# Key sums with the features as stationary operand, and expert steps with all transposes behind both products

**Trace summary.** The page is one execution under the profiler, slowest core; times in us unless marked ns, Lnnn a source line. Parts: engine busy times, 40 slices in busy tenths (PEclk is TensorE's granted clock), DMA queues, the critical chain, the costliest instruction groups (busy, mean ns, idle before and its releaser), DMA issues. The chain is left out here.

```text
span 1448.4 us, 35152 instructions
## 1 busy us (share of the span) xinstructions
PE 1406.9 (97%) x10822; PEld 1201.7 (83%) x10822; DVE 773.3 (53%) x1395; ACT 595.5 (41%) x1044; POOL 514.5 (36%) x574
## 2 busy tenths in 40 slices
PE   7999999999899999999999999789999999999997
PEld 6999999999778888888888888668888888888886
DVE  4888888898865233244533234556223454344352
ACT  5888887888414222232422223313112233223231
POOL 3445554555542323332432333542222222222221
PEclk9999999999999999999999999899999999999999
DMA  5544444448344111133322122443211442343211
GB/s 131 121 109 104 113 102 106 109 121 227 108 161 161 38 37 46 41 93 88 116 83 38 45 40 93 98 146 129 77 45 49 148 161 95 104 152 103 95 43 36
DMA packets 180856, 141.67 MB, mean 98 GB/s; under 512 B 131131, under 2 KB 149947, under 8 KB 180160
## 3 DMA queue, kind: packets, MB, share of 16 engines
q1 hardware_dynamic: 156976, 92.43, 22.5%
q0 software_dynamic: 19936, 46.42, 11.4%
q10 hardware_dynamic: 3760, 0.33, 0.2%
HBM read 105.92 MB, written 32.67 MB: 96 GB/s over the span
## 5 line engine op out<-in xcount | busy, mean ns | idle before, releaser
L1774 PE MATMUL bank<-wts,hh 128*128 (+1 forms) x1280 | 326.8, 397 | 1.3 <-ACT hh L882 1.0
L1774 PEld LDWEIGHTS bank<-wts,hh 128*128 128x128 f32 x1280 | 235.1, 189 | 55.0 <-issue 9.2
L1757 PE MATMUL bank<-wts,xh 128*128 (+1 forms) x640 | 260.8, 407 | 10.9 <-issue 6.6
L882 ACT ACTIVATE hh<-bank 128x512 fp32r<-128x512 f32 x160 | 87.0, 595 | 428.5 <-PE bank L1804 428.4
L1759 PE MATMUL bank<-wts,xl 128*128 (+1 forms) x640 | 253.0, 395 | 0.0
L1758 PE MATMUL bank<-wts,xh 128*128 (+1 forms) x640 | 252.1, 394 | 0.0
L1382 DVE TENSOR_SCALAR ys<-bank,pair 128x512 f32<-128x512 f32 x80 | 60.0, 751 | 288.1 <-PE bank L1774 288.0
L1774 PE MATMUL bank<-wts,hl 128*128 (+1 forms) x640 | 171.8, 390 | 0.0
L1372 DVE TENSOR_SCALAR hid<-bank 128x512 f32<-128x512 f32 x80 | 55.2, 690 | 205.7 <-PE bank L1759 205.2
L661 POOL DMA_INDIRECT out<-ys,pair x40 | 40.6, 1016 | 324.2 <-DVE ys L1382 296.4
L661 POOL DMA_INDIRECT x_tokens<-ys,pair x43 | 43.7, 1016 | 315.5 <-DVE ys L1382 301.7
(11 more groups left out here) (297 smaller groups left out, 2335.8 us busy)
## 6 DMA issues: line engine op xcount, KB each, us to landing
raw<-in_moe_w SPq DMA_DIRECT2D x52, 1024.0 KB, 7.8
ks<-in_k SPq DMA_DIRECT2D x64, 128.0 KB, 3.0
qs<-in_q SPq DMA_DIRECT2D x64, 128.0 KB, 3.7
vs<-in_v SPq DMA_DIRECT2D x64, 128.0 KB
x_tokens<-xo SPq DMA_DIRECT2D x32, 256.0 KB, 2.7
wts<-raw POOLq DMA_DIRECT2D x4, 1024.0 KB, 9.3
xin<-x_tokens,pair POOLq DMA_INDIRECT x86, 4.2
bins<-pair,idx POOLq DMA_INDIRECT x83, 4.0
```

The source lines that it names most:

```text
L882: eng.activation(hh[:, half * 4:half * 4 + 4, :].rearrange("p a n -> p (a n)"), src[:, :], ACT.Copy).then_inc(s_hh, 1)
L1757: eng.matmul(dst[:, :], xh[:, c, :], wh, start=c == 0, stop=False)
L1774: last = eng.matmul(b_y[:, :], h_[:, c, :], wts[:, bass.ds(p_, 1), s_, at:at + D], start=c + m + s_ == 0, stop=c + m == FC)
```

**Timings so far.**

- median of 3 runs: 1446.77 us
- profiled execution, its own time: 1450.22 us
- its span in the profile: 1448.4 us
- PE busy: 1406.9 us (97%)
- PE weight load (PEld) busy: 1201.7 us (83%)
- DVE busy: 773.3 us (53%)
- ACT busy: 595.5 us (41%)
- POOL busy: 514.5 us (36%)
- mean granted TensorE clock: 0.988

**Task.**

```python
batch, n_heads, seq, head_dim, d_feat = 8, 8, 576, 64, 128
def phi(x):
    proj = x @ w_phi
    proj = proj - max(abs(proj), axis=-1)
    return concatenate([exp(proj), exp(-proj)], axis=-1)
q_p, k_p = phi(q), phi(k)
kv = einsum('bhsf,bhsd->bhfd', k_p, v); z = sum(k_p, axis=2)
x = (einsum('bhsf,bhfd->bhsd', q_p, kv) / (q_p . z + 1e-06)).reshape(4608, 512)
# each of two layers, N, D, E, F = 4608, 512, 8, 1024:
e = argmax(x @ w_gate (+ modality_bias[modality_id] in layer 1), axis=1)
x = gate_weight * (relu(x @ w1[e]) @ w2[e])      # layer 2 also times sigmoid(x @ w_output_gate)[e]
```

**Modification.** Attention: kh, kl, vh and vl are gone. The sums over keys are float32 products with 64 features of kp as stationary operand and v with its column of ones, 65 columns, as moving operand; features come out on partitions, so nothing is spread. The shared tile takes part for both heads with all 128 rows, against v tiles in which the other head's rows are zero. The sums are copied straight into the operand of the numerator, and once more (kvc) to be transposed on TensorE, copied (kvt) and multiplied by a block-diagonal arrangement of the gate weights (wgd), 16 columns a product. v has four places in memory (two tiles for the shared rows each), with semaphores of its own; a spare tile keeps the other addresses where they were. Experts: step n does the first product of tile n, then the second of tile n-1, then the transposes: x of tile n+1, hidden of tile n, output of tile n-1. The first product takes its two terms with xh first and waits for xl behind them; the orders on ScalarE and VectorE follow.

```diff
-            kp = sb("kp", [P, 9, 2 * FEAT], c=a)
-            kh = sb("kh", [P, 9, 2 * FEAT], f32r, c=a)
-            kl = sb("kl", [P, 9, 2 * FEAT], f32r, c=a)
-            vh = sb("vh", [P, 9, VP], f32r, c=a)
-            vl = sb("vl", [P, 9, DH], f32r, c=a)
-            kvt = sb("kvt", [VW, 4 * FEAT], c=a)
+            kp = sb("kp", [P, 2, CT, 2 * FEAT], c=a)
+            vs = [sb("vs0", [P, 10, VW], c=a)]
+            sb("apart", [P, ROOM], c=a)
+            kvc = sb("kvc", [P, 2 * P], c=a)
+            kvt = sb("kvt", [P, 2 * FEAT], c=a)
             kvs = sb("kvs", [P, 2, 2, NW], c=a)
-            msel = sb("msel", [VW, H, XW], c=a)
+            wgd = sb("wgd", [P, PPB, 2, E], c=a)
...
-            vs = [sb(f"vs{n}", [P, 9, VW], c=a) for n in range(3)]
+            vs += [sb(f"vs{n}", [P, 10, VW], c=a) for n in range(1, NV)]
...
                 if i >= 3:
                     eng.wait_ge(s_tq, i - 2)
-                    eng.wait_ge(s_vs, i - 2)
-                for src, dst, w in ((k, ks, DH), (q, qs, DH), (v, vs, VW)):
+                if i >= NV:
+                    eng.wait_ge(s_kv, i - NV + 1)
+                for src, dst in ((k, ks), (q, qs), (v, vs)):
                     s_ = src[b, h:h + 2]
                     main = s_[:, 0:MAIN * P, :].rearrange("h (p c) d -> p h c d", p=P)
-                    order = "p (c h) d -> p h c d" if w == DH else "p (h c) d -> p h c d"
-                    d_ = dst[r][:, 0:8, :].rearrange(order, h=2)
-                    done = s_load[r] if i or dst is vs else s_k0 if dst is ks else s_q0
+                    order = "p (h c) d -> p h c d" if dst is vs else "p (c h) d -> p h c d"
+                    d_ = dst[i % NV if dst is vs else r][:, 0:8, 0:DH].rearrange(order, h=2)
+                    done = s_vin[i % NV] if dst is vs else s_load[r] if i else s_k0 if dst is ks else s_q0
                     for h_ in range(2):
-                        eng.dma_start(d_[:, h_, :, 0:DH], main[:, h_]).then_inc(done, 16)
+                        eng.dma_start(d_[:, h_, :, :], main[:, h_]).then_inc(done, 16)
                     if i == 0 and dst is qs:
                         for half in range(2):
                             eng.dma_start(wphi[half * DH:(half + 1) * DH, :], w_phi).then_inc(s_wphi, 16)
                 for src, dst in ((k, ks), (q, qs), (v, vs)) if i else ((v, vs),):
-                    tail = vs[r][:, 8, 0:DH] if dst is vs else tl[r][:, 0 if dst is ks else 1, :]
                     for t in range(2):
+                        tail = vs[i % NV][:, 8 + t, 0:DH] if dst is vs else tl[r][:, 0 if dst is ks else 1, :]
...
-            def split_v(i):
-
-                r = i % 3
-                eng.wait_ge(s_load[r], loaded(i))
-                if i:
-                    eng.wait_ge(s_kv, 2 * i)
-                eng.tensor_copy(vh[:, :, 0:VW], vs[r][:, :, :]).then_inc(s_vh, 1)
-                eng.wait_ge(s_vh, i + 1)
-                eng.tensor_tensor(vl[:, :, :], vs[r][:, :, 0:DH], vh[:, :, 0:DH].bitcast(f32), ALU.subtract
-                                  ).then_inc(s_vs, 1)
...
-            def low_shared(i):
-
-                eng.wait_ge(s_kexp, 2 * i + 2)
-                eng.tensor_tensor(kl[:, MAIN, :], kp[:, MAIN, :], kh[:, MAIN, :].bitcast(f32), ALU.subtract
-                                  ).then_inc(s_kls, 1)
...
-            def evict_kvt(i, h):
-                eng.wait_ge(s_kv, 2 * i + h + 1)
-                eng.activation(kvt[:, 2 * h * FEAT:2 * (h + 1) * FEAT], (p_k, p_t)[h][0:VW, 0:2 * FEAT], ACT.Copy
-                               ).then_inc(s_kvt, 1)
+            def evict_kvc(i):
+                eng.wait_ge(s_kv, i + 1)
+                eng.activation(kvc[:, :].rearrange("p (g h d) -> p g h d", g=2, h=2),
+                               p_k[:, 0:4 * VW].rearrange("p (h g w) -> p g h w", h=2, g=2)[:, :, :, 0:DH], ACT.Copy
+                               ).then_inc(s_kvc, 1)
 
             def evict_kvs(i):
+                if i:
+                    eng.wait_ge(s_num, i)
+                eng.activation(kvs[:, :, :, 0:VW].rearrange("p h g w -> p (h g) w"),
+                               p_k[:, 0:4 * VW].rearrange("p (n w) -> p n w", w=VW), ACT.Copy)
+
+            def evict_kvt(i):
+                eng.wait_ge(s_tkv, i + 1)
+                eng.activation(kvt[:, :], p_t[:, 0:2 * FEAT], ACT.Copy).then_inc(s_kvt, 1)
+
+            def evict_gates(i):
                 eng.wait_ge(s_m, i + 1)
-                eng.activation(kvs[:, :, :, 0:XW].rearrange("p h g w -> p (h g) w"),
-                               p_k[:, 0:4 * XW].rearrange("p (n w) -> p n w", w=XW), ACT.Copy
-                               ).then_inc(s_kvs, 1)
+                eng.activation(kvs[:, :, :, VW:XW].rearrange("p h g e -> p g h e"),
+                               p_k[:, 4 * VW:4 * XW].rearrange("p (g h e) -> p g h e", g=2, h=2), ACT.Copy
+                               ).then_inc(s_kvg, 1)
 
             def evict_xk(i):
...
-            def exp_k(i, h, dst, sign):
+            def exp_k(i, h, sign):
 
                 part, ready = ((slice(0, MAIN), s_dk), (slice(MAIN, 9), s_dt))[h]
-                done = s_kh if dst is kh else s_kexp
-                if dst is kh and sign == 1:
+                if sign == 1:
                     eng.wait_ge(ready, i + 1)
                     if i:
-                        eng.wait_ge(s_kl, 2 * i)
-                        eng.wait_ge(s_kls, i)
+                        eng.wait_ge(s_kv, i)
                 half = slice(0, FEAT) if sign == 1 else slice(FEAT, 2 * FEAT)
-                last = eng.activation(dst[:, part, half], dk[:, part, :], ACT.Exp, scale=float(sign))
+                last = eng.activation(kp[:, :, :, :].rearrange("p h c f -> p (h c) f")[:, part, half], dk[:, part, :],
+                                      ACT.Exp, scale=float(sign))
                 if sign == -1:
-                    last.then_inc(done, 1)
+                    last.then_inc(s_kexp, 1)
 
             def exp_q(i):
...
             for i in range(PAIRS + 1):
                 if i < 3:
                     router_loads((0, 2, 1)[i])
                 if i:
-                    for h in range(2):
-                        evict_kvt(i - 1, h)
+                    evict_kvc(i - 1)
+                    evict_kvs(i - 1)
+                    evict_kvt(i - 1)
                 if i < PAIRS:
-                    exp_k(i, 0, kh, 1)
+                    exp_k(i, 0, 1)
                 if i:
-                    evict_kvs(i - 1)
+                    evict_gates(i - 1)
                 if i + 1 < PAIRS:
                     evict_xk(i + 1)
                 if i < PAIRS:
-                    exp_k(i, 0, kh, -1)
-                    exp_k(i, 0, kp, 1)
-                    exp_k(i, 0, kp, -1)
+                    exp_k(i, 0, -1)
                 if i % PPB == 2 and i > PPB:
                     route_exp(i // PPB - 1)
                 if i < PAIRS:
-                    for dst in (kh, kp):
-                        for sign in (1, -1):
-                            exp_k(i, 1, dst, sign)
+                    for sign in (1, -1):
+                        exp_k(i, 1, sign)
                 if i + 1 < PAIRS:
                     evict_xq(i + 1)
...
                 if now and sure(n):
                     relu_half(n)
-                    if group_end:
-                        copy_yt(n - 2)
-                    round_x(n + 1)
                 elif now:
-                    if group_end:
-                        copy_yt(n - 2)
                     with eng.If(use[n] != 0):
                         relu_half(n)
-                        if not last_of(n):
-                            round_x(n + 1)
                     with eng.Else():
                         eng.wait_ge(s_ra, n)
                         eng.sem_inc(s_ra, 1)
+                if n - 3 in ends[:-1]:
+                    route_exp2(ends.index(n - 3))
+                if ends_group(n - 2):
+                    copy_products((n - 2) // R)
+                if now and sure(n):
+                    round_x(n + 1)
+                    round_hidden(n)
+                elif now:
+                    with eng.If(use[n] != 0):
+                        if not last_of(n):
+                            round_x(n + 1)
+                        round_hidden(n)
+                    with eng.Else():
                         if n == SURE + G:
                             round_x(n + 1)
                         elif not last_of(n):
                             eng.wait_ge(s_xh, n + 1)
                             eng.sem_inc(s_xh, 1)
+                        eng.wait_ge(s_hh, 2 * n)
+                        eng.sem_inc(s_hh, 2)
                     if n == TILES - 1:
                         with eng.If(more != 0):
                             round_x(n + 1)
                         with eng.Else():
                             eng.wait_ge(s_xh, n + 1)
                             eng.sem_inc(s_xh, 1)
-                if n - 3 in ends[:-1]:
```

(282 more changed lines are left out.)

50 lines of the change are left out of this document (19 added, 31 removed).

**Outcome.** The edit cost 3.5% of the run time.

The changed kernel takes 1498.97 us (median of 4 runs, 1492.18 to 1501.97) against 1446.98 us before (1446.68 to 1447.59): ratio 1.0352, interval 1.0317 to 1.0388. It is 52 us slower; 21 us less had been forecast.

The account below looks back on a forecast made before the run. It took TensorE to bound the kernel where the change acts, in attention only just. Savings of 8 us (key sums), 9 us (product entries) and some 4 us (group steps) sum to 21 us, to 1426 us, range 1409 to 1440 us.

Parts of the forecast that it names:

- the attention cycle: Attention, per pair of heads: VectorE's chain stays and only the key sum shortens, by 0.25 us over 32 pairs: 8 us.
- one entry into the products fewer: Expert steps: one entry into products fewer saves 0.12 us in each of 80 steps, 9 us.
- the steps that end a group of two tiles: Expert group steps, in which transposes stood in mid product: some 4 us saved.
- TensorE to be full in an expert step: Expert steps: TensorE is full, with twelve matmuls after a block of transposes taking 2.85 us, the next twelve 2.73 us.
- strongest way to the other side: Expert steps: x transposed only after the second product; TensorE waiting 0.5 us a step loses 40 us, 1466 us; slower 0.07.
- the rival: Expert steps: later x leaves rounding and subtraction about 1.4 us, so TensorE may wait 0.5 us a step; 1466 us; slower 0.07.

**Why the prediction was wrong.**

The main cause of the outcome: TensorE's queue of instructions no longer runs ahead at the end of an expert step. In layer 1 it now stops at the transposes of y, the output of the tile before, until VectorE has scaled it, then loads two registers and works out addresses, and the next product starts 1.79 us after the output is ready (749.81 to 751.60). With the register loads put ahead of the transposes it followed after 0.87 us (737.34 to 738.21). Layer 1 steps with a router product are 0.73 us longer by the change and those without 1.13 us, 28.8 us in 36 steps. In layer 2 the queue stops at the wait for xh, the rounded high part of the next x, and 0.54 us pass from the end of that wait to the product (1198.34 to 1198.88), the last 0.34 us of them with the array idle; steps are 0.57 us longer, 19.2 us in 34 steps. Another 9.5 us were lost between the two stretches, and 9.8 us gained in the attention stage of that trace.

With the register loads put ahead of the transposes, and nothing else changed, steps 0 to 36 fell from 507.6 to 480.4 us (478.8 in the kernel before), and the kernel from 1498.97 to 1477.51 us. With x transposed between the products again, layer 2 steps fell from 12.86 to the 12.29 us of the kernel before. With the loads put behind the wait for xh instead, layer 2 steps rose from 12.86 to 14.02 us, while the same edit in the kernel before left them at 12.29. With the loads early and, in layer 2, x between the products, the kernel took 1465.99 us; of what remains above the 1447.52 us of the kernel before, 15.7 us lie in the passage between the layers (156.6 against 140.9 us) and are not explained by this cause.

The Trainium skill, "Perfetto Trace Analysis", section "Sequencer Loop", says that a sequencer reads one instruction after the other, pushes those for the engine into a queue and carries out control instructions itself. The trace agrees in that the register loads have a record of their own on the sequencer and come when the stream reaches them: they start 0.06 us after the scaled output is ready (749.81 and 749.87). The same section has an engine instruction wait for its semaphore after it was pushed, which by itself would not hold the loads back; here the measurement decides, since they started right behind the scaled output in all 32 steps.

Point by point:

- The prediction took the attention cycle to be VectorE's chain plus the key sums, of which only the sums shorten, by 0 to 0.3 us: 0.25 us a pair, 8 us in all. The mechanism was right. The sums fell by 0.50 us, since 80 passes take 2.49 us, 31 ns each and not 34 to 38, 0.17 us were lost again between the dq transposes and the sums, and a pair went from 11.21 to 10.88 us. The worth of it in the whole kernel was overrated: with the new attention stage and the old expert steps the kernel took 1443.06 us, 4.5 us less than the 1447.52 of the kernel before beside it. In its trace 7 us are lost in one pair of 17.87 us, which waits 4.1 us for transfers and then runs at half clock, a cost for which the sum had no term.
- It took one entry into the products fewer to save 0.12 us a step, 9 us. In layer 2 the size was right: the second product takes 5.44 us instead of 5.58. In layer 1 it takes 5.49 instead of 5.56 us in steps without a router product, and 5.58 as before in those with one. All of it was given back several times over at the other end of the same step.
- It took the steps that end a group of two tiles to give some 4 us more, since no transposes stand in mid product. No gain shows: those steps, in which the router's product stands, went from 13.91 to 14.64 us, and with the register loads early they take 13.90 us, as in the kernel before. No run changed this alone.
- It took TensorE to be full in an expert step, and therefore counted what leaves it as time saved. This is the step that failed. It was full because every wait of a step was over early and its queue ran 1.5 to 3 us ahead (the loads at 711.77, the product at 714.81). The change takes a switch away and spends the lead. The sum had a term for matmuls and none for the register loads and addresses between them, though the sequencer's records of the kernel before show the two loads with their checks at 1.1 us (711.77 to 712.87). Exposed, they and the addresses cost 0.73 to 1.13 us a step in layer 1, and the addresses alone 0.57 us in layer 2.
- Its strongest way to the other side was that x is transposed too late for ScalarE and VectorE, 0.5 us a step, 1466 us. The place, the sign and for layer 2 the size were near (0.57 us), and the wait for xh is indeed the one that ends last there. But xh was ready at 1198.30, before the last transpose was through, so what the product waited for was the address arithmetic behind that wait. In layer 1 the cause was another: with x back between the products its steps got slower still (15.08 and 14.40 us). Because the rival was priced by the rounding alone, it had no term for layer 1's wait for the scaled output, the larger half, and it was held too unlikely (0.07).

Left open: the last four steps of layer 1 and the passage to layer 2 are 9.5 us longer (140.9 to 150.4). The steps that may be empty have the same order and branches as well; none of the runs changed those alone. Nor was it tried to let y wait one step more, as the kernel before does. The start of the first product moved between 371.8 and 380.3 us in programs with the same attention stage and the new expert order, which blurs the totals but not the step lengths.

**What to carry to other kernels.**

When an engine is said to be full, look also at how far its queue runs ahead: the register loads and address arithmetic of the next step were free here only while earlier work was still in the array. Before reordering, write down for each step which wait now ends last and what the sequencer must do between it and the next matmul, and put loads of registers ahead of that wait. Its mark here was idle time whose releaser is "issue", once per step in front of the first matmul with a runtime address (47.3 us).

**What the runs showed of the hardware.**

- A register load on TensorE's sequencer takes 0.30 us; two of them with checks and moves 1.09 us (749.865 to 750.951), and from the first address arithmetic of a product to its first matmul it is 0.39 us (751.206 to 751.60), 0.54 us from the wait ahead of it (1198.34 to 1198.88). With the loads of 64 steps put behind a wait that is over early nothing changed (1447.86 against 1447.12 us); behind a wait that ends last the same loads cost 1.16 us a step (12.86 to 14.02 us).
- float32 matmuls with 64 stationary columns, alternating between the two halves of the array, took 31 ns a recorded pass for 65 moving columns (80 passes in 2.49 us) and 38 ns for 74 (72 passes in 2.73 us, 254.87 to 257.60 in the kernel before).
- With a wait of 4.1 us, ended at 339.83 us, TensorE came to half its clock (0.50 in 340 to 344 us, 1.2 instead of 2.4 GHz), and it had all of it again from 348 us on: the wait of 4.1 us for a transfer cost 3 us more behind it (a pair of 17.87 us instead of 10.88).
